# Attention, low-rank mix, MLP and gated attention in one kernel: a third PSUM bank for the transposes of one score tile in five, and the output scale in three operations

**Profiler page.** The page is one execution under the profiler, slowest core; times in us unless marked ns, Lnnn a source line. Parts: engine busy times, 40 slices in busy tenths (PEclk is TensorE's granted clock), DMA queues, the critical chain, the costliest instruction groups (busy, mean ns, idle before and its releaser), DMA issues.

```text
span 1061.6 us, 20037 instructions
## 1 busy us (share of the span) xinstructions
PE 992.3 (93%) x6812; PEld 903.2 (85%) x6812; DVE 485.1 (46%) x1322; ACT 446.4 (42%) x1154; POOL 152.9 (14%) x145
## 2 busy tenths in 40 slices
PE   7999999999988999999999999999878889889896
PEld 4787787878776899999999999999877878778785
DVE  5666666666657752211211221211255564655642
ACT  5666666666655451111111111111236555464552
POOL 4323324242320000000000000000132011020000
PEclk8999999999999999999999999999977989889888
DMA  8544443444300253000000000000000001111111
GB/s 201 125 106 118 111 122 92 116 102 111 90 12 27 88 164 81 2 1 1 1 2 0 0 0 0 0 0 0 0 23 23 23 23 41 27 32 36 44 41 49
DMA packets 90530, 54.08 MB, mean 51 GB/s; under 512 B 67280, under 2 KB 75472, under 8 KB 90480
## 3 DMA queue, kind: packets, MB, share of 16 engines
q1 hardware_dynamic: 89280, 53.13, 19.5%
q10 hardware_dynamic: 1200, 0.30, 0.1%
HBM read 34.46 MB, written 4.79 MB: 37 GB/s over the span
## 4 chain that ended last, share of the span: by engine, by line
PE 85%; DVE 5%; issue 5%; ACT 2%; POOL 1%; DMA 1%; SPq 0%; DVEq 0%; POOLq 0%; ACTq 0%
PE slot L744 10%; PE slot L746 10%; PE slot L745 10%; PE ptp L788 7%; PE ptp L744 7%; PE ptp L745 7%; PE ptp L746 7%; PE slot L768 5%; PE O L744 4%; PE O L745 4%; PE O L746 4%; PE slot L769 4%; PE slot L873 3%; PE slot L839 2%; DMA KX<-QK 1%
## 5 line engine op out<-in xcount | busy, mean ns | idle before, releaser
L1094 ACT ACTIVATE Pb<-biased,row_min 64x576 f32<-64x576 f32 (+4 forms) x240 | 145.3, 605 | 161.6 <-DVE row_min L1359 159.7
L1538 DVE SCALAR_TENSOR_TENSOR hlo<-ptp,hhi 128x288 fp32r<-128x288 f32 x128 | 58.5, 457 | 283.7 <-ACT hhi L1237 283.5
L1237 ACT ACTIVATE hhi<-ptp 128x288 fp32r<-128x288 f32 x128 | 52.6, 411 | 315.7 <-PE ptp L746 315.7
L744 PE MATMUL slot<-hhi,w2hi 128*128 128x288 f32 x512 | 151.0, 295 | 0.5 <-DVE hlo L1538 0.5
L744 PE MATMUL ptp<-uhi,w1hi 128*128 128x288 f32 x512 | 151.4, 296 | 0.0
L745 PE MATMUL ptp<-ulo,w1hi 128*128 128x288 f32 x512 | 151.2, 295 | 0.0
L746 PE MATMUL slot<-hhi,w2lo 128*128 128x288 f32 x512 | 150.7, 294 | 0.0
L745 PE MATMUL slot<-hlo,w2hi 128*128 128x288 f32 x512 | 150.6, 294 | 0.0
L746 PE MATMUL ptp<-uhi,w1lo 128*128 128x288 f32 x512 | 150.5, 294 | 0.0
L788 PE MATMUL ptp<-identf,Pb 128*128 128x128 f32 (+1 forms) x720 | 116.8, 272 | 22.1 <-issue 19.7
L1359 DVE CUSTOM_DVE_ANT_0 biased<-slot,ncum 64x576 f32<-64x576 f32 (+4 forms) x160 | 86.5, 541 | 106.1 <-PE slot L772 88.0
(11 more groups left out here) (163 smaller groups left out, 1888.3 us busy)
## 6 DMA issues: line engine op xcount, KB each, us to landing
KX<-QK SPq DMA_DIRECT2D x48, 288.0 KB, 4.0
ncum<-neg_cum SPq DMA_DIRECT2D x32, 288.0 KB, 3.9
qkn<-in_q SPq DMA_DIRECT2D x32, 128.0 KB, 2.9
vn<-in_v SPq DMA_DIRECT2D x32, 128.0 KB, 3.9
w1raw<-in_moe_w_ch SPq DMA_DIRECT2D x16, 256.0 KB, 2.7
w2raw<-in_moe_w_ch SPq DMA_DIRECT2D x16, 256.0 KB, 2.9
out<-osb SPq DMA_DIRECT2D x16, 256.0 KB, 2.0
qkn<-in_k SPq DMA_DIRECT2D x30, 128.0 KB, 2.5
```

The costliest lines, as they stand in the source:

```text
L744: pe.matmul(out_ap, a[0], b[0], start=first, stop=False)
L1094: act.activation(Pb[i][0:w, 0:n], biased[0:w, m % 2, 0:n], ACT.Exp, bias=row_min[0:w, m % 10:m % 10 + 1], scale=-1.0, accum_out=row_sum[u] ...
L1237: act.activation(hhi[f % 2][:, :], hidden_bank(f), ACT.Relu).then_inc(h_hi, 1)
L1538: dve.scalar_tensor_tensor(out=hlo[f % 2][:, :], in0=hidden_bank(f), scalar=0.0, in1=hhi[f % 2][:, :], op0=ALU.max, op1=ALU.subtract).then ...
```

**Old kernel.**

| | before |
|---|---|
| median of 3 runs | 1058.1 us (1058.07 to 1063.31) |
| profiled execution, its own time | 1063.74 us |
| its span | 1061.6 us |
| TensorE matmul busy | 992.3 us (93%) |
| VectorE busy | 485.1 us (46%) |
| ScalarE busy | 446.4 us (42%) |
| GpSimd busy | 152.9 us (14%) |
| chain of work that ended last | TensorE 85%, VectorE 5%, issue 5% |
| granted TensorE clock, mean | 0.955 |

**Task.**

```python
def _attn_ref(q, k, v, s):                 # B=4, H=8, S=576, D=64
    scores = q @ k.T / sqrt(D)
    cum = np.cumsum(np.maximum(s, 0.0), axis=-1)
    bias = -(cum[:, :, :, None] - cum[:, :, None, :])
    scores = np.where(causal, -1000000000.0, scores + np.minimum(bias, 0.0))
    attn = softmax(scores)                 # eps 1e-9 in the sum
    return attn @ v

x = attn_out as (B, S, 512)
h = x.T @ U @ V                            # rank 32, over the sequence
u = x + h.T
x = u + relu(u @ w_ch1) @ w_ch2            # 512 -> 2048 -> 512
# then, for each of 4 experts of head size 64: causal attention of x,
# a projection by wo[e], weighted by a softmax over the 2 largest of 4 gate logits
out = sum over the chosen experts of w_e * (softmax(q k.T / 8) @ v @ wo[e])
```

**Change tried.** The third tile of a head in order of work (128 queries by 256 keys) is transposed into the first bank of `O`, columns 0 to 255, in place of `ptp[0]`; the others keep two banks between them, tiles 1 and 4 in `ptp[0]`, 2 and 5 in `ptp[1]`. So the wait of a tile before its transposes is on the `PTlo` 2, 2, 5, 3, 3 tiles back, for the five tiles in order, where it was 2 for all. In that first bank the products for the first 64 queries are now two closed groups of accumulation, one for each head, at columns 448 and 384. The scale of a pair, one operation on 128 x 576, becomes three: 128 x 512 from the second bank, and 64 x 64 for each head from the first.

```diff
+        PT_AT = [ptp[0], ptp[1], O[:, 0, 0:448], ptp[0], ptp[1]]
+        PT_BACK = [2, 2, 5, 3, 3]
+        FIRST_AT = [448, 384]
...
             pe.wait_ge(ph.exped, at(m - LAG + 1, 20, d))
-            if exists(d, m - LAG - 2):
-                pe.wait_ge(ph.pt_lo, at(m - LAG - 1, 20, d))
+            back = PT_BACK[n % NT]
+            if exists(d, m - LAG - back):
+                pe.wait_ge(ph.pt_lo, at(m - LAG - back + 1, 20, d))
             hold(pe)
             for j in range(i + 1):
-                last = pe.transpose(ptp[n % 2][:, j * w:(j + 1) * w], Pb[i][0:w, j * P:(j + 1) * P],
+                last = pe.transpose(PT_AT[n % NT][:, j * w:(j + 1) * w], Pb[i][0:w, j * P:(j + 1) * P],
                                     identf[0:w, 0:w])
...
-                    dst = O[:, b, 512 + lo_ - hi:512] if b == 0 else O[:, b, lo_ - lo:hi - lo]
+                    dst = O[:, b, FIRST_AT[h]:FIRST_AT[h] + TAIL] if b == 0 else O[:, b, lo_ - lo:hi - lo]
...
-                    last = product(pe, dst, (Vhi[u][:, j, h, :], Vlo[u][:, j, h, :]), p, h == 0 and j == 0,
-                                   h == 1 and final)
+                    last = product(pe, dst, (Vhi[u][:, j, h, :], Vlo[u][:, j, h, :]), p,
+                                   (b == 0 or h == 0) and j == 0, (b == 0 or h == 1) and final)
...
             dve.wait_ge(ph.pv_done, at(2 * pair + 2, 4, d))
             wait_slot_read(dve, ph, *norm_at)
-            rows = O[:, :, :].rearrange("p b n -> p (b n)")[:, 512 - TAIL:512 - TAIL + S]
-            dve.tensor_tensor(dst, rows, norm[:, :], ALU.mult).then_inc(ph.o_done, 1)
+            dve.tensor_tensor(dst(slice(0, P), TAIL, S), O[:, 1, :], norm[:, TAIL:S], ALU.mult)
+            for h in range(2):
+                rows = slice(h * D, (h + 1) * D)
+                last = dve.tensor_tensor(dst(rows, 0, TAIL), O[rows, 0, FIRST_AT[h]:FIRST_AT[h] + TAIL], norm[rows, 0:TAIL],
+                                         ALU.mult)
+            last.then_inc(ph.o_done, 1)
```

More of the change, by code:

```diff
@@ L1107, in act_pt @@
             act.activation(pt_tile(PThi[h], i, w),
-                           ptp[n % 2][:, 0:(i + 1) * w].rearrange("p (j w) -> p j w", w=w), ACT.Copy)\
+                           PT_AT[n % NT][:, 0:(i + 1) * w].rearrange("p (j w) -> p j w", w=w), ACT.Copy)\
                .then_inc(ph.pt_hi, 1)
@@ L1369, in dve_pt @@
             dve.wait_ge(ph.pt_hi, at(m - LAG, 20, d))
-            dve.tensor_tensor(pt_tile(PTlo[h], i, w), ptp[n % 2][:, 0:(i + 1) * w].rearrange("p (j w) -> p j w", w=w),
+            dve.tensor_tensor(pt_tile(PTlo[h], i, w), PT_AT[n % NT][:, 0:(i + 1) * w].rearrange("p (j w) -> p j w", w=w),
                               pt_tile(PThi[h], i, w), ALU.subtract).then_inc(ph.pt_lo, 1)
@@ L1475, in body_a @@
                             rb = next(z for y_, z in phA.plan[kind] if y_ == ("RB", 1 - u))
-                            dve_scale(dve, phA, d, u - 1, (rb, d), xT[:, bass.ds(at(0, S, n), S)])
+                            dve_scale(dve, phA, d, u - 1, (rb, d), lambda rows, lo, hi: xT[rows, bass.ds(at(lo, S, n), hi - lo)])
                     elif x[0] == "N":
@@ L1485, in _ @@
             dve_factor_rows(dve, phA, 2 * D_A)
-            dve_scale(dve, phA, D_A, -1, (phA.plan["flush"][0][1], 0), xTv[:, 2 * D_A - 1, :])
+            dve_scale(dve, phA, D_A, -1, (phA.plan["flush"][0][1], 0), lambda rows, lo, hi: xTv[rows, 2 * D_A - 1, lo:hi])
             barrier(dve)
@@ L1660, in body_c @@
                             rb = next(z for y_, z in phC.plan[kind] if y_ == ("RB", 1 - u))
-                            dve_scale(dve, phC, d, u - 1, (rb, d), y[:, :])
+                            dve_scale(dve, phC, d, u - 1, (rb, d), lambda rows, lo, hi: y[rows, lo:hi])
                         if (u, h, i) == (0, 1, 4) and exists(d, -1):
@@ L1678, in _ @@
             dve_factor_rows(dve, phC, 2 * D_C)
-            dve_scale(dve, phC, D_C, -1, (phC.plan["flush"][0][1], 0), y[:, :])
+            dve_scale(dve, phC, D_C, -1, (phC.plan["flush"][0][1], 0), lambda rows, lo, hi: y[rows, lo:hi])
             y_low(1, B - 1)
```

**Effect.** Change in run time: +0.73%.

| | before | after |
|---|---|---|
| median of 9 runs each | 1058.68 us | 1069.36 us |
| range of the runs | 1058.07 to 1065.9 us | 1065.39 to 1074.11 us |
| profiled execution, its own time | 1063.74 us | 1066.64 us |
| its span | 1061.6 us | 1064.8 us |
| VectorE busy | 485.1 us | 496.8 us |

The ratio is 1.0073, 95% interval 1.0045 to 1.0101: slower, by 7.7 us of 1058.7 (4.8 to 10.7). That is also how far the means lie apart (1061.0 and 1068.7 us); the medians lie 10.7 us apart. The profiled execution of before was one of its longer ones, so the two traces lie only about 3 us apart, at nearly the same granted clock (0.955 and 0.956). The MLP takes the same time in both: from the end of the first phase to the last `hlo` product it is 444.0 us (765.4 - 321.4 and 770.0 - 326.0).

A forecast was written before the change was run, and what follows sets the result against it. The prediction took TensorE to set the pace in the attention phases. About 6 us for the longer scale less 3 us for freed waits gave +3 us: 1061 us, between 1053 and 1067.

The forecast's parts named there:

- Where the longer scale would land: Scale ends at 123.25, transposes at 123.31, next pair's first products load at 123.36: a longer scale delays TensorE almost at once.
- The size of a scale operation: VectorE scale: 0.21 us estimated for 64 columns; three operations take 1.11 us against 0.75, 0.36 more.
- The discount: Longer scale over 24 pairs: 8.6 us at most, cut to about 0.25 a pair, 6 us, for overlap and later stops.
- The step that failed: Whole kernel: added scale time less freed waits, 6 - 3 = +3 us, predicting 1061 us.
- The other term: One-block tile's 0.18 us stop for the 512-key PTlo freed: at most about 2.9 us over 16 first-phase pairs.
- The rival that was named: TensorE runs ahead, 0.39 us stops shrink, longer scale hides: about 1050 us; faster by over 0.5% given 0.17.

**Why the forecast of a small slowdown was right in kind and too small.**

**The outcome.** The forecast was 3 us slower, 1061 us, between 1053 and 1067, with a chance of 0.33 for a slowdown of over 0.5%. The kernel became 7.7 us slower (4.8 to 10.7). The median of its nine runs, 1069.4 us, lies above the range; the ratio on the 1058.1 us from which the forecast started gives 1065.8, inside it.

**The main cause.** The change is slower because the output's scale became three VectorE operations, and the last of them releases TensorE's next products. Put into the old kernel alone, the three operations cost 0.79% (interval 0.45 to 1.13), as much as the whole change (0.73%, 0.45 to 1.01); with the scale in one operation again, the rest of the change is 0.40% faster (0.11 to 0.70). It is the release that counts, and not VectorE's time: 0.56 us of other VectorE work a pair right behind the release cost nothing that can be measured (ratio 0.9986, 0.9961 to 1.0011), and a scale in five operations made it 1.04% (0.73 to 1.34).

**How the later release becomes time: less by the stops themselves than by the clock.** The rows are pairs of the first phase, from one scale to the next, at full and at lower granted clock: two of the kernel before, two of the old kernel with the three operations alone, two of the changed kernel. Columns after the stretch: its length, busy time and instructions of TensorE, its weight load, VectorE, ScalarE and GpSimd, granted clock, DMA share, GB/s.

```profile
103.92:122.50 18.58, 17.76 (x127) 14.72 (x127) 12.18 (x40) 12.28 (x36) 6.42 (x5) 1.00 0.45 111
178.18:197.78 19.60, 19.13 (x127) 15.97 (x127) 12.20 (x39) 12.29 (x36) 6.40 (x5) 0.91 0.44 105
...
103.96:122.52 18.56, 17.63 (x127) 14.72 (x127) 12.53 (x42) 12.27 (x36) 6.42 (x5) 1.00 0.46 111
122.52:142.47 19.95, 19.17 (x127) 16.00 (x127) 12.62 (x42) 12.18 (x36) 6.38 (x5) 0.91 0.44 104
...
85.14:103.58 18.44, 17.54 (x127) 14.58 (x127) 12.70 (x42) 12.27 (x37) 6.40 (x5) 1.00 0.46 112
103.58:123.40 19.82, 18.76 (x127) 15.77 (x127) 12.79 (x41) 12.15 (x37) 6.37 (x5) 0.91 0.42 104
```

At full clock the three operations alone leave a pair as long as it was (18.56 and 18.58 us), and the changed kernel's pair is 0.1 us shorter. The 0.30 us are taken up 4 us later, where TensorE waits for a subtraction on GpSimd (`cut`): the transposes behind it start 5.03 us after the scale's start before, and 5.02 us with the three operations, now without a stop.

```profile
108.95 0.63 PE L873 MATMUL slot<-identf,cut 128*128 128x128 f32 x4 [0.16 <-POOL cut L615]
...
108.98 0.63 PE L873 MATMUL slot<-identf,cut 128*128 128x128 f32 x4
```

The pairs at lower clock are the difference. Each holds a stretch at half the clock that begins within 1 us of the first products in `O`. In the pair around 104 us of the changed trace, the two stops of 0.47 and 0.38 us go over into it:

```profile
104.70:108.00 3.30, 3.23 (x12) 2.67 (x12) 0.66 (x3) 0.98 (x3) 3.22 (x2) 0.50 0.00 0
108.00:111.00 3.00, 3.00 (x23) 2.62 (x22) 2.27 (x6) 1.38 (x4) 0.33 (x1) 0.99 0.16 62
```

0.50 is 1.2 GHz and 0.99 nearly 2.4. Of the first 14 pairs, 3 have such a stretch in the kernel before, 5 with the three operations alone, 6 in the changed kernel (two of them twice as long, 21.2 us), and 3 with the scale in one operation again. These 14 pairs take 261.3, 265.3, 267.9 and 260.1 us. The changed kernel's 6.6 us more are thus some 8 us of half-clock pairs, less 14 times 0.1 us.

The runs say the same without a trace. The median granted clock was 0.957 for 38 runs of the old kernel, 0.9545 with the three operations alone, 0.952 for the changed kernel, 0.951 with five operations and 0.960 with the third bank and one operation. The old kernel alone runs from 1067.0 us at 0.952 to 1057.3 at 0.964, 0.8 us for each 0.001, so an estimate for 0.005 less is 4 us. Where the clock was between 0.952 and 0.957, the old kernel took 1065.2 us in the mean (22 runs) and the changed one 1067.2 (5 runs), 2 us more. No experiment set the clock by itself, so that the stops bring on the half-clock stretches is read from this order and from where the stretches begin, and not shown by a run that holds it apart.

**Where the longer scale would land: right.** The forecast read from the trace that the scale ended 0.06 us ahead of the transposes beside it and that the next products started at once, so that any lengthening would stop TensorE. In the changed trace it stops at 22 of 24 pairs.

**The size of a scale operation: right.** 0.21 us was worked out for 64 columns from two other sizes, and 0.218 was measured. The three follow each other with some overlap, so that the scale is 1.04 us long and not 1.11, 0.30 more than before and not 0.36. The Trainium skill, "VectorE: DVE Perf Modes", in its section on the errata of SBUF sources, gives (N + 151)/0.96 ns for a float32 add of two tensors: an estimate by it is 224 ns for 64 columns and 691 for 512, and the trace agrees within 3% (218 and 680) for this product, although one source lay in PSUM here.

**The discount: sound, and at full clock too small.** From at most 8.6 us the forecast took off a third, because "operations overlap and TensorE would have stopped later anyway", which left 0.25 us a pair, 6 us. Overlap alone leaves 0.30 us a pair, 6.6 us of new stops. The second ground holds further than was counted: at full clock a pair of the first phase loses nothing, since the wait for GpSimd takes the delay up. At half the clock that wait is gone, and the pair is 0.35 us longer (19.95 and 19.60).

**The step that failed: the sum knew stops only.** It added lengths of stops as if each cost its length at any clock, and put the granted clock at nothing, though its mean stood at 0.955 before. Longer stops came with a lower clock, 0.952 against 0.957 in the runs, and over half of the 7.7 us goes with it: about 4 by the estimate above, where about 2 are left at equal clock. That the forecast's 3 us is near what is left at equal clock is partly luck, since its two terms are not what happened inside a pair.

**The other term: the freed wait.** The forecast set 2.9 us against the loss, 0.18 us for the one-block tile at each of 16 pairs, "and little in the experts' phase". A stop of 0.18 us stood at only five of the 16; with two others of 0.7 us, at the phase's start and end, it was 2.3 us there, and 1.6 us in the experts' phase. Bank and waits alone are worth 4.2 us (1.2 to 7.4). In the first phase this is not plain gain: without the longer scale, nine stops of 3.3 us in all stand before GpSimd's subtraction, where it was 0.5 us, since TensorE only comes earlier to a place where GpSimd is not done; a full-clock pair gains 0.1 us.

**What stays open.** In the experts' phase the pairs differ too much in clock to tell what the stops cost there; in the changed trace that phase was 1.4 us shorter, at a granted clock of 0.90 against 0.88. Each kernel has one trace, so the counts of half-clock pairs are of one execution each.

**The rival that was named** was that freed waits would let TensorE run ahead, shrink the stop of 0.39 us before the transposes of the 512-key tile, and bring about 1050 us. That stop stayed, 6.6 us in 16 pairs of the first phase before and 7.6 after, because this tile still waits for the tile two back. With the third bank and the scale in one operation it was 7.6 too.

**What to carry to other kernels.**

Ask of each operation that a change cuts in pieces who is waiting for the last piece: a small VectorE operation (0.18 us for 32 columns, 0.22 for 64, 0.68 for 512) puts a release off if the release hangs on it, by 0.30 us with three operations here and 0.44 with five, and costs nothing that could be measured if it can stand behind the release. A stop that grows or shrinks is worth its length only up to the next wait in the period: here a wait for GpSimd took up 0.30 us of delay, and gave back little of a freed wait. So don't add up stops alone; compare whole periods at the same granted clock, and count how many periods run at the lower one.

**What the runs showed of the hardware.**

VectorE's product of two SBUF tiles, 64 x 128 in float32, took 0.27 us at its shortest and 2.97 at its longest beside GpSimd's work on SBUF, and ended when GpSimd's subtraction did; 48 of them made the kernel 6.5% slower. A reduction of the same tile, with one source, took 0.265 to 0.284 us every time at the same place. The Trainium skill, "SBUF — State Buffer", section "Who interferes with whom", says that a VectorE instruction with two SBUF inputs contends with a GpSimd instruction that reads SBUF, over a shared pair of ports that works as an exclusive lock, and that a reduction never contends on trn2; the traces agree, with these numbers.
